# Linear attention in halves of a chunk: values and state in one stationary tile, scores and queries in one moving tile

### What does this kernel compute?

```python
for t in range(S):                                     # B, H, S, D = 4, 8, 768, 48
    state = alpha[:, :, t, :, None] * state + einsum('bhd,bhe->bhde', k[:, :, t], v[:, :, t])
    y[:, :, t] = einsum('bhd,bhde->bhe', q[:, :, t], state)
# x = y as (4, 768, 384)
gate = sigmoid(causal_conv5(x, conv_w)); x = (gate * (x @ w_val)) @ w_out
u = x + real(fft(fft(x, axis=1), axis=2))
out = u + relu(layernorm(u) @ w_ch1) @ w_ch2           # 384 -> 1536 -> 384
```

### Which lines change?

Each chunk is worked in two halves of 64 tokens. `keyed` holds, for each half, 64 rows of values beside 48 rows of state, and `asked` the masked scores of the half beside its scaled queries, so that one matmul makes state over queries and values over scores together. The scores are made 64 by 64, only for pairs of tokens of the same half. The state is now also brought up to the middle of the chunk (`middle`) for the second half. The queries of one head of each pair are copied to the other partitions by ScalarE. The sum, the state and the copies stand one slot ahead of the outputs. The last chunk of a sequence, which had no sum, has one for its first half.

```diff
-                sch += attention(n, c, "sum", "y", "state") ...           # all in slot s
+                slots[s - 1] += attention(n, c, "sum", "state", "mid") + attention(n, c + 1, "blk")
+                slots[s] += attention(n, c, "ya", "y")
...
 scores_of
-                    for e, ps in enumerate((evens, odds)):
-                        last = pe.matmul(ps[:, p, :], kd_[rows, p, 1:CW], qd_[rows, p, :], start=True, stop=True)
+                    for half in range(2):
+                        for e in range(2):
+                            last = pe.matmul(by_head[half * HC:(half + 1) * HC, e, p, :],
+                                             kd_[rows, p, 1 + half * HC:1 + (half + 1) * HC],
+                                             asked[rows, n % 2, half, p, 1, :], start=True, stop=True)
...
 chunk_sum
+                pe.wait_ge(s_mask, 2 * n + 2)
                 for p in range(NP):
+                    for half in range(2 if c < NCH - 1 else 1):
                         for quarter in range(4):
-                            last = pe.matmul(sums[rows, p, 0:DH], kdT[:, quarter, p, :], v_in[:, c % 2, p, first:first + DH], ...)
+                            last = pe.matmul(key_sums[dims, half, p, :], kdT[rows, quarter, p, :],
+                                             keyed[rows, c % 2, half, p, first:first + DH], ...)
...
 y_of -> y_half(b, c, half), called as "ya" and "y"
-                    for x, (first, width) in enumerate(((0, DA), (2 * DH - DA, DA), (DA, 2 * DB))):
-                        for p in range(NP):
-                            pe.matmul(ys[32 * p:32 * p + 32, x, :], st[:, p, first:first + width], qd_[:, p, :], ...)
                 for x, e, first, width in ((0, 0, 0, DA), (1, 1, VW - DA, DA), (2, 1, DH, 2 * DB), (2, 0, DA, DB)):
                     for p in range(NP):
-                        last = pe.matmul(ys[32 * p:32 * p + width, x, :], v_[:, p, first:first + width], scores[:, e, p, :], ...)
+                        last = pe.matmul(ys[32 * p:32 * p + width, x, tokens_], keyed[rows, c % 2, half, p, first:first + width],
+                                         asked[rows, n % 2, half, p, place_of(half, e), :], ...)
...
 VectorE, mask
-                    dve.tensor_tensor(scores, evens_odds, mask, ALU.mult)               # 128 x 1024
+                    for half in range(2):                                              # 64 x 512 each
+                        dve.wait_ge(s_dup, 2 * n + half + 1)
+                        dve.tensor_tensor(asked[rows, n % 2, half, :, :, :], formed, mask[rows, rows], ALU.mult)
 VectorE, state
-                        dve.tensor_tensor(state_new[:, :, :], new, state[:, (c + 1) % 2], ALU.add)
-                    dve.tensor_tensor(state[:, c % 2], new, fin, ALU.mult)
+                    dve.tensor_tensor(middle[:, :, :], key_sums[:, 0], before, ALU.add)
+                    if c < NCH - 1:
+                        dve.tensor_tensor(state[:, :, :], key_sums[:, 1], middle[:, :, :], ALU.add)
+                        dve.tensor_tensor(state[:, :, :], state[:, :, :], fin, ALU.mult)
 ScalarE
+                elif kind == "scale":  two copies of 64-token queries across partitions (asked)
+                elif kind == "mid":    two copies middle -> keyed
-                elif kind == "scores": two copies state -> blocks
+                elif kind == "blk":    two copies state -> keyed
```

More of the change, by code:

```diff
@@ L30 @@
 CW = CH + 1
+HC = CH // 2
+KR = HC + DH
 WN = ["wval", "wout", "cos", "nsin", "w1", "w2"]
@@ L40, in attention @@
     return [(kind, b, c, 0) for kind in kinds
-            if not (kind in ("sum", "state", "kt", "kx") and c == NCH - 1) and not (kind == "kx" and b < KEYS_FROM)]
+            if not (kind == "kx" and b < KEYS_FROM) and not (kind == "blk" and c == 0)]
 def x_parts(kind, half):
@@ L70, in prologue @@
             sch += attention(0, c + 1, "inv", "scale")[c == 0:]
-        sch += attention(0, c, "sum", "y", "state") + EARLY.get(c, [])
+        sch += attention(0, c, "sum", "ya", "state", "mid")
         if c + 1 < NCH:
-            sch += attention(0, c + 1, "scores")
+            sch += attention(0, c + 1, "blk", "scores")
+        sch += attention(0, c, "y") + EARLY.get(c, [])
         if c + 2 < NCH:
@@ L118, in front @@
     return sch + [("t", b, 0, 0), ("t", b, 1, 0), ("comb", b, 0, 0), ("zsum", b, 2, 0)]
-FIRST = {"pair": (0, 13), "stat": (5, 19), "scores": (1, 7, 10, 14, 18, 22), "y": (7, 10, 14, 18, 22, 25),
+FIRST = {"pair": (0, 13), "stat": (5, 19), "scores": (1, 7, 10, 14, 18, 22), "y": (7, 10, 14, 18, 22, 26),
          "load": (None, 3, 7, 10, 14, 18, 26), "inv": (None, 4, 8, 11, 15, 19, 28), "scale": (None, 5, 9, 12, 16, 20, 30),
-         "kx": (0, 6, 9, 13, 17, None, 31), "ux": ((6, 8), (17, 19)),
+         "kx": (0, 6, 9, 13, 17, 21, 31), "ux": ((6, 8), (17, 19)),
          "wlo": ((1, 1, "w1"), (2, 1, "w2"), (6, 2, "w1"), (7, 2, "w2")), "x": (15, 26), "gate": (25, 36),
          "taps": ((16, 16, 17, 17, 19, 19, 20, 20, 21, 21, 23, 24), (29, 29, 31, 31, 32, 32, 33, 33, 34, 34, 35, 35))}
-LATER = {"pair": (0, 6), "stat": (2, 9), "scores": (None, 1, 6, 10, 14, 18), "y": (2, 6, 10, 14, 18, 21),
+LATER = {"pair": (0, 6), "stat": (2, 9), "scores": (None, 1, 6, 10, 14, 18), "y": (2, 6, 10, 14, 18, 22),
          "load": (None, None, 3, 6, 10, 14, 22), "inv": (None, None, 4, 7, 11, 15, 24), "scale": (None, None, 5, 8, 12, 16, 26),
-         "kx": (None, 1, 5, 9, 13, None, 27), "ux": ((5, 7), (13, 15)),
+         "kx": (None, 1, 5, 9, 13, 17, 27), "ux": ((5, 7), (13, 15)),
          "wlo": (), "x": (12, 24), "gate": (21, 36),
@@ L161, in mlp @@
             if s is not None:
-                slots[s] += attention(n, c, "sum", "y", "state") if c >= 0 else []
+                if c >= 0:
+                    slots[s - 1] += attention(n, c, "sum", "state", "mid")
+                    slots[s - 1] += attention(n, c + 1, "blk") if c + 1 < NCH else []
+                    slots[s] += attention(n, c, "ya", "y")
                 slots[s] += attention(n, c + 1, "scores", "kt", "mask") if c + 1 < NCH else []
@@ L183, in mlp @@
             steps = slots[g * NF + f]
-            early = [st for st in steps if st[0] in ("sum", "y", "state", "scores")]
+            early = [st for st in steps if st[0] in ("sum", "ya", "y", "state", "scores")]
             sch.append(("h", b, g, f))
@@ L358, in build @@
         starts = sb("starts", [128, NP, CW])
-        qd = sb("qd", [128, 2, NP, CH])
+        asked = sb("asked", [128, 2, 2, NP, 2, HC])
         kdT = sb("kdT", [128, 4, NP, 32])
[L361 to L364, removed]
+        state = sb("state", [128, NP, DH])
+        middle = sb("middle", [128, NP, DH])
         xT = sb("xT", [128, K, PAD + S])
@@ L392, in build @@
         assert nc.sbuf_base <= top, (nc.sbuf_base, top)
[L394 to L395 removed]
+        evens_odds = ctx.enter_context(nc.psum_tensor("evens", [128, 2, NP * 128], F32))
+        by_head = evens_odds[:, :, 0:NP * HC].rearrange("j e (p t) -> j e p t", p=NP)
+        key_sums = evens_odds[:, :, NP * HC:NP * (HC + DH)].rearrange("d a (p v) -> d a p v", p=NP)
         sums = ctx.enter_context(nc.psum_tensor("sums", [128, NP, 128], F32))[:, :, :]
@@ L402, in buffers, with by_halves, place_of @@
             if b == 0 and c % 2:
-                return (q_in2, k_in2, a_in2), (lam2, kd2, qd[:, 1])
-            return (q_in, k_in, a_in), (lam, kd, qd[:, c % 2])
+                return (q_in2, k_in2, a_in2), (lam2, kd2)
+            return (q_in, k_in, a_in), (lam, kd)
         def tokens(t):
             return t[:, :, 1:CW]
+        def by_halves(t):
+            return t.rearrange("d p (a t) -> d a p t", a=2)
+        def place_of(half, e):
+            return e if half == 0 else 1 - e
         def part(t, i, j):
@@ L462, in build @@
         s_fin = sem("last_decay_copied")
+        s_clear = sem("key_tiles_cleared")
+        s_dup = sem("queries_moved")
+        s_mid = sem("middle_state_ready")
+        s_midc = sem("middle_state_copied")
         s_end = sem("end_inverse_ready")
@@ L564, in load_values @@
             def load_values(b, c):
+                if (b, c) == (0, 0):
+                    sp.wait_ge(s_clear, 1)
                 wait_for(sp, s_y, b * NCH + c - 1)
-                sp.dma_start(v_in[:, c % 2], v[b, c]).then_inc(s_v[c % 2], 16)
+                for a in range(2):
+                    rows = slice(a * HC, (a + 1) * HC)
+                    sp.dma_start(keyed[rows, c % 2, a], v[b, c, rows]).then_inc(s_v[c % 2], 16)
             def quarters(t, i):
@@ L729, in _ @@
                                    ACT.Copy, scale=wconv[:, f, 0:1]).then_inc(s_tap0, 1)
-                elif kind == "scores":
+                elif kind == "scale":
                     n = b * NCH + a
[L732 to L740, removed]
+                    act.wait_ge(s_qd, n + 1)
+                    moved = asked[:, n % 2]
```

(119 more changed lines are left out.)

11 lines of the change are left out of this document (6 added, 5 removed).

### What does the profiler show before the change?

The page is one execution under the profiler, slowest core; times in us unless marked ns, Lnnn a source line. Parts: engine busy times, 40 slices in busy tenths (PEclk is TensorE's granted clock), DMA queues, the critical chain, the costliest instruction groups (busy, mean ns, idle before and its releaser), DMA issues.

```text
span 546.9 us, 13458 instructions
## 1 busy us (share of the span) xinstructions
PE 539.7 (99%) x5539; PEld 519.1 (95%) x5539; DVE 397.7 (73%) x874; ACT 207.3 (38%) x487; POOL 13.0 (2%) x29
## 2 busy tenths in 40 slices
PE   8999999999999999999999999999999999999997
PEld 7989999899999999999999999999999999999997
DVE  8998889989857786989767486998936484653322
ACT  5555554424352135325262134325334133422221
POOL 0010000000000000000000000000000000000000
DMA  8878111444212010455322001246300000022000
GB/s 267 245 271 302 44 44 55 125 153 129 71 53 75 31 44 24 135 138 172 96 62 68 29 1 45 85 139 189 90 1 30 28 2 1 1 59 78 13 28 30
DMA packets 36301, 47.21 MB, mean 86 GB/s; under 512 B 11632, under 2 KB 25200, under 8 KB 35984
## 3 DMA queue, kind: packets, MB, share of 16 engines
q1 hardware_dynamic: 34080, 40.97, 25.3%
q0 software_dynamic: 1728, 5.11, 2.7%
q10 hardware_dynamic: 432, 0.27, 0.2%
HBM read 35.32 MB, written 11.01 MB: 85 GB/s over the span
## 4 chain that ended last, share of the span: by engine, by line
PE 92%; DVE 5%; issue 1%; ACT 1%; DVEq 0%; POOL 0%; POOLq 0%
PE bank L1083 44%; PE bank L1172 27%; PE evens L1110 4%; PE bank L1157 4%; PE bank L1152 3%; PE bank L1240 2%; PE bank L1203 2%; PE sums L1134 2%; DVE w_lo L1006 1%; PE bank L1179 1%; PE bank L1274 1%; PE bank L1209 1%; PE bank L1284 1%; PE sums L1119 1%; DVE h_lo L1065 0%
## 5 line engine op out<-in xcount | busy, mean ns | idle before, releaser
L1065 DVE SCALAR_TENSOR_TENSOR h_lo<-bank,h_hi 128x256 fp32r<-128x256 f32 x144 | 60.1, 418 | 93.9 <-ACT h_hi L802 89.5
L1083 PE MATMUL bank<-unT_hi,w_hi 128*128 128x256 f32 x432 | 123.3, 285 | 0.9 <-DVE h_lo L1065 0.7
L1083 PE MATMUL bank<-unT_lo,w_hi 128*128 128x256 f32 x432 | 122.2, 283 | 0.0
L802 ACT ACTIVATE h_hi<-bank 128x256 fp32r<-128x256 f32 x144 | 55.0, 382 | 175.3 <-PE bank L1083 175.1
L1083 PE MATMUL bank<-unT_hi,w_lo 128*128 128x256 f32 x432 | 121.4, 281 | 0.0
L1172 PE MATMUL bank<-w_hi,h_hi 128*128 128x384 f32 x288 | 98.8, 343 | 0.0
L1172 PE MATMUL bank<-w_lo,h_hi 128*128 128x384 f32 x288 | 97.6, 339 | 0.0
L1172 PE MATMUL bank<-w_hi,h_lo 128*128 128x384 f32 x288 | 97.3, 338 | 0.0
L1083 PEld LDWEIGHTS bank<-unT_hi,w_hi 128*128 128x128 f32 x432 | 81.2, 188 | 3.3 <-DVE h_lo L1065 1.2
L1083 PEld LDWEIGHTS bank<-unT_hi,w_lo 128*128 128x128 f32 x432 | 81.6, 189 | 0.0
L1083 PEld LDWEIGHTS bank<-unT_lo,w_hi 128*128 128x128 f32 x432 | 81.4, 189 | 0.0
(11 more groups left out here) (187 smaller groups left out, 958.5 us busy)
## 6 DMA issues: line engine op xcount, KB each, us to landing
v_in<-in_v_dram SPq DMA_DIRECT2D x24, 224.0 KB, 3.0
w_raw<-in_w_dram SPq DMA_DIRECT2D x2, 2304.0 KB, 10.6
a_in<-in_alpha_dram SPq DMA_DIRECT2D x44, 96.9 KB, 2.3
q_in<-in_q_dram SPq DMA_DIRECT2D x44, 96.0 KB, 2.2
k_in<-in_k_dram SPq DMA_DIRECT2D x44, 96.0 KB, 2.3
turned_blocks<-turned SPq DMA_DIRECT2D x15, 256.0 KB, 2.3
kdT<-turned_blocks SPq DMA_DIRECT2D x60, 64.0 KB, 2.0
out_dram<-u POOLq DMA_DIRECT2D x18, 192.0 KB, 2.3
```

What stands on the lines that cost most here:

```text
L802: act.activation(h_hi[:, f % HBUF, :], ps[:, 0:GW], ACT.Relu).then_inc(s_hi, 1)
L1065: dve.scalar_tensor_tensor(h_lo[:, f % HBUF, :], ps[:, 0:GW], 0.0, h_hi[:, f % HBUF, :].bitcast(F32), ALU.max, ALU.subtract).then_inc(s_re ...
L1083: last = pe.matmul(ps, l, r, start=(i == 0), stop=(i == len(mms) - 1))
```

### What were the times without the change?

| what | value |
|---|---|
| median of three runs | 548.92 us (548.6 to 549.03) |
| the profiled execution's span | 546.9 us |
| TensorE (PE) busy | 539.7 us, 99% |
| weight loads (PEld) busy | 519.1 us, 95% |
| VectorE (DVE) busy | 397.7 us, 73% |
| ScalarE (ACT) busy | 207.3 us, 38% |
| VectorE busy, 20 to 30 us (prologue) | 9.51 of 10 us |
| VectorE busy, 90 to 150 us (mostly the first sequence's MLP) | 55.56 of 60 us |
| VectorE busy, 210 to 330 us | 93.00 of 120 us |
| TensorE's share of the chain that ended last | 92% |

### What happened to the run time?

Run time went up by 7.9%.

The changed kernel took 592.8 us (591.28 to 593.06) against 548.97 us before on the same chip: a ratio of 1.079, 95% interval 1.078 to 1.081. It is 44 us slower.

The account below looks back on a forecast made before the run. TensorE was taken to bound the kernel, busy in 99% of the span. Some 13 us saved, less 4.5 for departures, 3 for the prologue and 1 for stalls, gave about 4.5 us faster: 544.4 us, range 539 to 550.5.

Parts of the forecast that it names:

- The matmuls: a middle chunk falls by about 0.85 us: TensorE's attention groups inside MLPs: scores 0.55 to 0.85, outputs 0.98, sum 0.72 us; some 13 us saved over three sequences.
- The second departure from the MLP: TensorE going off to the attention twice for each chunk: perhaps 0.25 us each, 18 times, 4.5 us back.
- 1 us of stalls in the first MLP, and none in the others: First MLP, where VectorE is nearly full: 1 us allowed for stalls; no such term for the other MLPs.
- The prologue costs 3 us, as VectorE bounds it: First sequence's attention: VectorE's added 0.45 us a chunk and the longer chain cost some 3 us in all.
- Strongest way to the other side: Small matmuls held by issue and weight loads, sum doubled, prologue still paying: about 551 us; chance of slower 0.16.

### Why was the prediction wrong?

The prediction was 544.4 us, 4.5 us faster, with 550.5 as the upper end; measured were 592.8 against 548.97. **The main cause of the loss is that the change turned a stream nearly without waits into a chain through TensorE, VectorE, ScalarE and a DMA: TensorE's idle time rose from 7.2 to 43.9 us of the span, while the matmuls themselves became cheaper.** With three sources of those waits taken away together (the middle state not copied, the copies of queries moved behind the scores, the turned keys not read back from DRAM) the kernel took 569.65 us, which gives back 23 of the 44 us.

- *The matmuls: a middle chunk falls by about 0.85 us.* Right, with a term at its edge. Undisturbed, scores fell from 1.09 to 0.63 and the outputs from 1.64 to 1.03; the sum doubled, from 0.36 to 0.74, the whole of what had been allowed. The chunk went from 3.09 to 2.40 us, 0.69 less. The last chunk's half sum, 32 matmuls, took 0.47 us.
- *The second departure from the MLP: 0.25 us each.* Right in size. In the kernel of before, with the sum alone moved one slot ahead, the 15 departures cost between 0.17 and 0.28 us each beside the wait. What was missed is that wait: at the earlier place the sum stands for the turned keys on their way back from DRAM, 4.1 us in that kernel, which took 556.53 us.
- *1 us of stalls in the first MLP, and none in the others.* This is the step that failed most. The share of busy time of VectorE and ScalarE was read, not the time at which they deliver. The second half of the outputs needs sum, VectorE's addition, ScalarE's copy, all within one slot of some 2 to 3 us, and VectorE and ScalarE each have other work ahead of it in a fixed order. TensorE waited 16.7 us for the copied middle state in the whole span and 11.0 ahead of sums. The three MLP stages grew by 25.6 us, and their idle time on TensorE by 24.3 (25.7 in place of 1.4). Without the waits each would have been about 2 us shorter and not 3: with the three edits TensorE's busy time in the second and third was 1.9 and 1.8 us below that of before (126.4 in place of 128.3 us, 126.1 in place of 127.9), cheaper groups and second departures together.
- *The prologue costs 3 us, as VectorE bounds it.* This step failed too: it cost 18.4. The term was VectorE's added work, 0.45 us a chunk, which is about right (two masks of 0.69 in place of one of 1.22, one more addition of 0.36). But VectorE stopped being the bound: its busy time from 20 to 30 us fell from 9.51 to 5.05. Now the mask must precede the sum, the sum the next scores, and ScalarE's copies the outputs, so the engines take turns, and the five distances from chunk to chunk came to 45.4 us in place of 30.1. TensorE's idle time in the prologue rose from 2.6 to 14.9 us: 3.5 ahead of outputs for the copied middle state, 2.5 for the first mask, 4.6 in three gaps that wait for nothing, the rest in smaller ones. The later copies of queries took 4.9 us off the prologue, all three edits 6.1.
- *Strongest way to the other side: small matmuls held by issue and weight loads, so that scores and outputs hardly shrink, 551 us.* The direction came true by another road. Of its steps only the doubled sum held, while scores and outputs did shrink, and the measured 592.8 lies 42 us above it: the waits had no place in this rival either.

The waits replace each other, and this is what hid them from single edits. Without the copies of the middle state the kernel gained 4 us, with the copies of queries moved 8.5, with the turned keys not read back nothing (594.09 us), although in the last one the sum's wait for the transfer disappeared: the outputs' wait for the middle state grew from 16.7 to 22.9 us in exchange.

The clock did not start the loss, but it adds to it. In the prologue it fell to 0.50 from 14.0 to 24.2 us, behind a wait of 2.5 us ahead of the first sum; with identity matmuls in the gaps it was 0.91 from 10 to 30 us, the taps went from 4.5 back to 2.6 us, and the kernel still took 592.71 us. In the MLPs of the changed kernel the clock was 0.50 from 119.8 to 123.2, from 171.0 to 177.8 and from 270.0 to 273.4 us, behind waits, while TensorE was busy nearly throughout. There the matmuls of a `down` step came every 0.32 us in place of 0.175, so these 13.6 us cost some 6 us, as an estimate by that ratio. That uses up what the cheaper groups saved. The Trainium skill, "TensorE: Matmul & The Clock Gate", Part 1, says that the gate passes full rate or half rate by how busy the array has lately been; the trace agrees (0.50 behind the gaps, 1.0 once the stream is dense again).

What stays open: 12.4 us of the prologue's loss were left with the three edits together. Inside it lie the first sum's wait for the mask (2.9 us there), a stretch of 10.2 us at the clock of 0.50, and gaps inside groups that wait for nothing (1.2, 0.4, 1.5, 0.9 and 0.9 us). The traces say more of these gaps. They are not in the kernel of before. They stand behind the same counts of matmul records whatever matmuls stand there: behind 221 in the changed kernel and in all five runs that edit it, behind 598 and 973 in all but the one with identity matmuls added. And each of 0.8 us or more in the prologue ends 1.3 to 1.6 us after a transfer of 16 KB on the instruction queue (q8) has ended: in the changed kernel the transfers end at 16.78, 34.66 and 56.01 us and the gaps at 18.13, 36.05 and 57.38. In the kernel of before the first such transfer ended at 14.30 us, 3.2 us ahead of the matmul behind the 221st. There are 55 such transfers, for TensorE's 13,966 matmuls and weight loads, in place of 44 for 11,078, some 250 to a transfer both times. All this points to TensorE's instructions arriving late. No run isolates it, nor the reason (the loads of inputs at the same time may be one), nor what the time would be without the gaps.

### What carries over to other kernels?

When a step that fed nobody soon becomes a link between two uses of the bounding engine (here sum, middle state, copy, outputs), cost it by when its engines get to it in their fixed order and not by their share of busy time. Here the time from sum to outputs was one slot, and the work that VectorE and ScalarE had ahead of the link filled it. Look for the transfer that an earlier place makes due sooner. And when one wait is taken away and nothing is gained, look at whether its neighbour grew by as much before the wait is acquitted: here three edits were worth 4, 8.5 and 0 us alone and 23 together.

### What did the runs show of the hardware?

- Splitting the contraction of the sum's matmuls into two row halves (64 x 32 tiles in place of 128 x 32) bought nothing: 64 instructions of 48 columns took 0.74 us and 32 took 0.36, some 11.5 ns each both times, though eight such tiles make up the area of one 128 by 128 and the two kinds write to different halves of a PSUM tensor.
- Scores in 64 by 64 tiles, four at a time, took 0.63 us for 32 instructions (19.5 ns each), where by the columns that moved, an estimate from the 1.09 us of before, it would have been 0.55. The outputs' 64 instructions of 64 columns took 1.03 us, 16 ns each.
- Two masks of 64 partitions by 512 took 0.69 us each, 1.38 together, against 1.22 for one of 128 by 1024: the two together go along the same 1024 elements of the free dimension with half the partitions, so halving the partitions saved nothing here, and the second instruction cost about 0.15 us.
- Gaps of 0.9 to 2.5 us without a named wait stood in streams of small matmuls, behind the same 221 records in six kernels, and each ended 1.3 to 1.6 us after a 16 KB transfer on the instruction queue: TensorE seems to have stood for its instructions.
- A wait of 2 to 3 us can be paid for twice: behind the 2.1 us wait that the early sum alone brought, the granted clock was 0.50 for 3.4 us of dense work.
